# u = x + h summed in natural order and turned through DRAM, attention moved up in the blocks, spatial weights loaded in blocks

**Profile.** How to read it: one execution, slowest core, us unless ns; L and a number is a source line. 1 busy time by engine, 2 the same in 40 slices (tenths; PEclk the granted TensorE clock), 3 DMA queues, 4 the chain that set the end, 5 groups by cost and what they waited for, 6 DMA issues and landing times.

```text
span 1233.0 us, 20629 instructions
## 1 busy us (share of the span) xinstructions
PE 1216.7 (99%) x8265; PEld 1048.9 (85%) x8265; DVE 544.8 (44%) x1169; ACT 318.3 (26%) x617; POOL 272.0 (22%) x367
## 2 busy tenths in 40 slices
PE   6999999999999999999999999999999999999998
PEld 5878888888888888888888888889989988998997
DVE  5354554463453563453552122155634642562452
ACT  4442211221111121211221121034323332432422
POOL 4571142242332342333231041040000000000000
PEclk9999999999999999999999999999999999999999
DMA  9563243242342351441410301030310210211001
GB/s 230 121 127 64 58 111 65 73 106 51 88 102 41 91 110 28 100 103 26 110 50 29 127 35 35 3 109 1 95 60 1 78 52 26 71 42 43 1 9 69
DMA packets 197215, 84.49 MB, mean 69 GB/s; under 512 B 168064, under 2 KB 177920, under 8 KB 197120
## 3 DMA queue, kind: packets, MB, share of 16 engines
q1 hardware_dynamic: 133088, 53.55, 17.0%
q0 software_dynamic: 10656, 23.61, 6.6%
q10 hardware_dynamic: 53376, 6.02, 3.4%
HBM read 57.13 MB, written 25.95 MB: 67 GB/s over the span
## 4 chain that ended last, share of the span: by engine, by line
PE 96%; SPq 1%; DMA 1%; DVE 1%; ACTq 0%; issue 0%; ACT 0%
PE acc L1338 24%; PE hid L1323 24%; PE acc L1191 15%; PE hid L1191 9%; PE side L1191 9%; PE side L1200 3%; PE side L1233 2%; PE side L1219 2%; PE side L1282 2%; PE side L1266 1%; PE side L1226 1%; SPq L525 1%; DMA k_pro<-in_k 1%; PE side L1229 0%; DMA qn<-in_q 0%; PE hid L1200 0%
## 5 line engine op out<-in xcount | busy, mean ns | idle before, releaser
L988 DVE SCALAR_TENSOR_TENSOR hidl<-hid,hidh 128x512 fp32r<-128x512 f32 x108 | 74.3, 688 | 224.9 <-ACT hidh L781 224.9
L1338 PE MATMUL acc<-hidh,w2h 128*128 128x512 f32 x432 | 171.8, 398 | 0.0
L1338 PE MATMUL acc<-hidh,w2l 128*128 128x512 f32 x432 | 168.7, 390 | 0.0
L1338 PE MATMUL acc<-hidl,w2h 128*128 128x512 f32 x432 | 168.6, 390 | 0.0
L781 ACT ACTIVATE hidh<-hid 128x512 fp32r<-128x512 f32 x108 | 64.6, 598 | 344.1 <-PE hid L1323 344.1
L658 POOL DMA_DIRECT2D vn<-in_v x126 | 77.0, 621 | 91.9 <-PE side L1282 91.8
L1338 PEld LDWEIGHTS acc<-hidh,w2l 128*128 128x128 f32 x432 | 81.2, 188 | 17.2
L1338 PEld LDWEIGHTS acc<-hidh,w2h 128*128 128x128 f32 x432 | 81.2, 188 | 16.9
L1323 PE MATMUL hid<-uh_a,w1h 128*128 128x512 f32 x240 | 94.9, 396 | 0.0
L1338 PEld LDWEIGHTS acc<-hidl,w2h 128*128 128x128 f32 x432 | 81.2, 188 | 15.5
L1323 PE MATMUL hid<-uh_a,w1l 128*128 128x512 f32 x240 | 93.7, 390 | 0.0
(11 more groups left out here) (301 smaller groups left out, 2732.0 us busy)
## 6 DMA issues: line engine op xcount, KB each, us to landing
x2l_raw<-x_scratch SPq DMA_DIRECT2D x32, 256.0 KB, 5.0
out<-out_tile SPq DMA_DIRECT2D x32, 256.0 KB, 2.0
vn<-in_v POOLq DMA_DIRECT2D x126, 64.0 KB, 2.5
kn<-in_k SPq DMA_DIRECT2D x448, 16.0 KB, 2.1
p_scratch<-prob POOLq DMA_DIRECT2D x24, 256.0 KB, 2.5
prob<-p_scratch POOLq DMA_DIRECT2D x96, 64.0 KB, 2.4
qn<-in_q ACTq DMA_DIRECT2D x324, 16.0 KB, 2.1
w1l_raw<-in_moe_w_ch SPq DMA_DIRECT2D x6, 512.0 KB, 5.1
```

The costliest lines, as they stand in the source:

```text
L988: return nc.vector.scalar_tensor_tensor(lo, src, 0.0, hi.bitcast(F32), op0=ALU.max, op1=ALU.subtract)
L1338: last = nc.tensor.matmul(acc[:, c, :], w, x, start=(f == 0 and e == 0), stop=(f == KF - 1 and e == len(ops) - 1))
```

**Old kernel.**

| | before |
|---|---|
| time, median of 3 runs | 1235.84 us (1235.23 to 1239.23) |
| profiled execution, its own time | 1234.86 us |
| its span | 1233.0 us |
| TensorE busy | 1216.7 us, 99% |
| TensorE weight loads busy | 1048.9 us, 85% |
| VectorE busy | 544.8 us, 44% |
| ScalarE busy | 318.3 us, 26% |
| GpSimd busy | 272.0 us, 22% |
| VectorE busy between 230 and 325 us | 45.4 us |
| share of the 16 DMA engines there | 0.36 |
| granted TensorE clock | 1.00 |
| chain that ended last | TensorE 96% |

**Reference program.**

```python
# q, k, v: (8, 8, 576, 64); 512 channels
scores = scale * q_c @ k_c^T          # chunks of 64 tokens
x = softmax(scores) @ v_c             # (8, 576, 512)
h = relu(x^T @ w_tok1) @ w_tok2       # 576 -> 256 -> 576
u = x + h^T
x2 = u + relu(u @ w_ch1) @ w_ch2      # 512 -> 1536 -> 512
a, b = split(relu(x2 @ w_in))         # 2 * 512
n = layer_norm(b)
out = (a * (w_spatial @ n + b_spatial)) @ w_out
```

**Patch.** For batches 2 to 7, h is computed with tokens on the partitions (HN, five jobs of six products of 512 columns, the last with a seventh that brings x's last 64 tokens). VectorE adds `xh` and `xl` to it (`sum_u`), the sum goes to DRAM in natural order, and comes back in blocks of 32 x 32, 16 transfers for each of the two parts of a batch; VectorE turns each block in place (`turn_u`), ScalarE makes the high part, VectorE the low one. Part B is wanted by the next block, part A by the one behind it. Attention's jobs stand earlier in the blocks, and the first scores in the block before. The spatial weights take the same way in blocks of 32 x 32, turned by VectorE in block 7, instead of by TensorE. The scratch, buffers and semaphores for this are added; buffers' places in SBUF change with them.

```diff
-    PLAN = {1: "SC.0 SC.1", 6: "PV.0 SC.2", 9: "PV.1 SC.3", 12: "PV.2 SC.4", 17: "PV.3 PV.4",
-            19: "M.0", 20: "M.1", 21: "UA.0 UA.1", 22: "UA.2 UA.3"}
+    PLAN_1 = {1: "SC.0 SC.1", 6: "PV.0 SC.2", 8: "PV.1 SC.3", 10: "PV.2 SC.4", 14: "PV.3 PV.4",
+              15: "M.0", 16: "M.1", 17: "HN.0 HN.1", 18: "HN.2 HN.3", 19: "HN.4"}
+    PLAN = {1: "PV.0 SC.2", 4: "PV.1 SC.3", 7: "PV.2 SC.4", 12: "PV.3 PV.4",
+            13: "M.0", 14: "M.1", 15: "HN.0 HN.1", 16: "HN.2 HN.3", 17: "HN.4"}
+    NEXT_1 = {20: "SC.0 SC.1"}
+    NEXT = {19: "SC.0 SC.1"}
     TURNS_0 = {22: (2, 1)}
-    TURNS = {5: (1, 2), 8: (1, 3), 11: (1, 4), 18: (2, 0), 19: (2, 1)}
-
-    TURNS_P = {6: 0, 9: 1, 12: 2, 16: 3, 17: 4}
+    TURNS_1 = {5: (1, 2), 7: (1, 3), 9: (1, 4), 18: (2, 0), 19: (2, 1), 23: (2, 2)}
+    TURNS = {3: (1, 3), 6: (1, 4), 17: (2, 0), 18: (2, 1), 23: (2, 2)}
+
+    TURNS_P_1 = {6: 0, 8: 1, 10: 2, 13: 3, 14: 4}
+    TURNS_P = {1: 0, 4: 1, 7: 2, 11: 3, 12: 4}
+
+    TURNS_A = {9: (0, 1), 10: (2, 3)}
+    TURNS_B_1 = {22: (0, 1), 23: (2, 3)}
+    TURNS_B = {21: (0, 1), 22: (2, 3)}
+
+    def turned_at(j, g):
+
+        if 2 <= j < B and g in TURNS_A:
+            return [("A", j, c) for c in TURNS_A[g]]
+        turns = TURNS_B_1 if j == 1 else TURNS_B
+        if 1 <= j < B - 1 and g in turns:
+            return [("B", j + 1, c) for c in turns[g]]
+        return []
+
+    def u_no(part, b, c):
+
+        if part == "B":
+            return 8 * (b - 2) + c + 1
+        return 8 * (b - 2) + 4 + c + 1
...
-    SPATIAL = {9: "WT.0", 10: "WT.1", 11: "WT.2", 12: "WT.3", 13: "WT.4", 14: "WR.0", 15: "WR.1"}
+    REST_1 = {4: "UB.0 UB.1", 5: "UB.2 UB.3"}
+
+    TURNS_W = {14: 0, 15: 1, 16: 2, 17: 3, 18: 4}
     def behind(j, g):
-        if j > B - 1:
+        if not 0 <= j < B - 1 or not 0 <= g < NG:
             return []
-        side = jobs(j, (REST if j > 0 else REST_0).get(g, ""))
-        if j < B - 1:
-            return side + jobs(j + 1, (PLAN if j > 0 else PLAN_0).get(g, ""))
-        return side + jobs(0, SPATIAL.get(g, ""))
+        side = jobs(j, (REST_0, REST_1, {})[min(j, 2)].get(g, ""))
+        side += jobs(j + 1, (PLAN_0, PLAN_1, PLAN)[min(j, 2)].get(g, ""))
+        if j + 2 < B:
+            side += jobs(j + 2, ({}, NEXT_1, NEXT)[min(j, 2)].get(g, ""))
+        return side
...
+            def u_out(b, t):
+
+                if t < KS:
+                    sp.wait_ge(u_ready, (b - 2) * KS + t + 1)
+                    sp.dma_start(u_dram[b, t * P:(t + 1) * P, :], x_nat[:, t, :]).then_inc(u_stored[t], DMA)
+                else:
+                    sp.wait_ge(sum_x, (b - 1) * NT)
+                    sp.dma_start(u_dram[b, KS * P:S, :], u_rem[REM:P, :]).then_inc(u_stored[t], DMA)
+
+            def u_in(part, b):
+                s0, s1, j, at_ = share("UA" if part == "B" else "UB", b)
+                sp.wait_ge(x2_ready, KC * (j - 1))
+                for t in range(s0 // P, (s1 + P - 1) // P):
+                    sp.wait_ge(u_stored[t], DMA * (b - 1))
+                for c in range(KC):
+                    for z in range(P // BLK):
+                        c0 = c * P + z * BLK
+                        sp.dma_start(ul_raw[j % 2][z * BLK:(z + 1) * BLK, c, at_:at_ + s1 - s0
+                                                   ].rearrange("r (k e) -> r k e", e=BLK),
+                                     u_dram[b, s0:s1, c0:c0 + BLK].rearrange("(k r) e -> r k e", r=BLK)
+                                     ).then_inc((b_loaded if part == "B" else a_loaded)[c], DMA)
+
+            def load_both(b, t):
+                load_k(b, t)
+                load_q(b, t)
+
             for j in range(1, B - 1):
                 b = j + 1
                 more = b + 1 < B
-                store_x2(j - 1)
+                if j == 1:
+                    store_x2(0)
+                    load_both(b, 3)
+                    load_both(b, 4)
+                else:
+                    load_both(b, 4)
+                    store_x2(j - 1)
+                    u_in("A", j)
+                for t in range(3) if more else ():
+                    load_both(b + 1, t)
+                for t in range(3):
+                    u_out(b, t)
+                u_in("B", b)
                 for t in range(3, NT):
-                    load_k(b, t)
-                    load_q(b, t)
-                for t in range(3) if more else ():
-                    load_k(b + 1, t)
-                    load_q(b + 1, t)
+                    u_out(b, t)
+                if more:
+                    load_both(b + 1, 3)
...
-            sp.wait_ge(side_full, number["UB", B - 1, KC - 1])
-            sp.dma_start(ws_raw[:, 0:KS, :],
-                         w_spatial[0:KS * P, :].rearrange("(t p) s -> p t s", p=P)).then_inc(ws_loaded, DMA)
-            sp.dma_start(ws_raw[0:REM, KS, :], w_spatial[KS * P:S, :]).then_inc(ws_loaded, DMA)
+            u_in("A", B - 1)
+            sp.wait_ge(side_full, number["HN", B - 1, KS])
+            for t in range(NT):
+                for z in range(P // BLK):
+
+                    c0 = t * P + z * BLK % rows(t)
+                    sp.dma_start(spatial_raw(t)[z * BLK:(z + 1) * BLK, :].rearrange("r (q c) -> r q c", c=BLK),
+                                 w_spatial[:, c0:c0 + BLK].rearrange("(q r) c -> r q c", r=BLK)
+                                 ).then_inc(ws_loaded[t], DMA)
...
+            def spatial_first(t):
+                act.wait_ge(ws_turned, t + 1)
+                nc.scalar.copy(spatial_high(t), spatial_raw(t)).then_inc(ws_hi, 1)
...
+            def high_of_u(part, b, c):
+                s0, s1, j, at_ = share("UA" if part == "B" else "UB", b)
+                cols = slice(at_, at_ + s1 - s0)
+                act.wait_ge(x2_stored, stored(j - 2))
+                act.wait_ge(u_turned, u_no(part, b, c))
+                nc.scalar.copy(uh[j % 2][:, c, cols], ul_raw[j % 2][:, c, cols]).then_inc(u_hi, 1)
...
+            def turn_spatial(t):
+                dve.wait_ge(ws_loaded[t], P // BLK * DMA)
+                raw = spatial_raw(t).bitcast(U32)
+                nc.vector.transpose(raw, raw).then_inc(ws_turned, 1)
+
+            def spatial_rest(t):
+                dve.wait_ge(ws_hi, t + 1)
+                low(spatial_low(t), spatial_raw(t), spatial_high(t)).then_inc(ws_lo, 1)
+
+            def sum_u(b, t):
+                bank = banks[BANKS["HN", b, t][0]]
+                dve.wait_ge(side_full, number["HN", b, t])
+                if t == KS:
+                    nc.vector.tensor_copy(u_rem[REM:P, :], bank[REM:P, :]).then_inc(sum_x, 1)
+                    return
+                nc.vector.tensor_tensor(x_nat[:, t, :], bank, xh[:, t, :].bitcast(F32), ALU.add).then_inc(sum_x, 1)
+                dve.wait_ge(sum_x, (b - 2) * NT + t + 1)
+                nc.vector.tensor_tensor(x_nat[:, t, :], x_nat[:, t, :], xl[:, t, :].bitcast(F32),
+                                        ALU.add).then_inc(u_ready, 1)
+
+            def turn_u(part, b, c):
+                s0, s1, j, at_ = share("UA" if part == "B" else "UB", b)
+                dve.wait_ge((b_loaded if part == "B" else a_loaded)[c], P // BLK * DMA * (b - 1))
+                raw = ul_raw[j % 2][:, c, at_:at_ + s1 - s0].bitcast(U32)
+                nc.vector.transpose(raw, raw).then_inc(u_turned, 1)
+
+            def low_of_u(part, b, c):
+                s0, s1, j, at_ = share("UA" if part == "B" else "UB", b)
+                cols = slice(at_, at_ + s1 - s0)
+                dve.wait_ge(u_hi, u_no(part, b, c))
+                low(ul[j % 2][:, c, cols], ul_raw[j % 2][:, c, cols], uh[j % 2][:, c, cols]).then_inc(u_lo, 1)
...
+                for part, b, c in turned_at(j - 1, NG - 1):
+                    low_of_u(part, b, c)
                 if j > 0:
                     residual(j - 1)
                 for g, (kind, f) in enumerate(GROUPS):
                             side_job(job)
                     if j == 0 and g == 0:
                         turn(1, 0)
-                    if j < B - 1 and g in (TURNS if j > 0 else TURNS_0):
-                        step, t = (TURNS if j > 0 else TURNS_0)[g]
-                        if j + step < B:
-                            turn(j + step, t)
-                    if 0 < j < B - 1 and g in TURNS_P:
-                        turn_p(j + 1, TURNS_P[g])
+                    for part, b, c in turned_at(j, g - 1):
+                        low_of_u(part, b, c)
+                    turns = (TURNS_0, TURNS_1, TURNS)[min(j, 2)]
+                    if j < B - 1 and g in turns and j + turns[g][0] < B:
+                        turn(j + turns[g][0], turns[g][1])
+                    for part, b, c in turned_at(j, g):
+                        turn_u(part, b, c)
+                    turns = TURNS_P_1 if j == 1 else TURNS_P
+                    if 0 < j < B - 1 and g in turns:
+                        turn_p(j + 1, turns[g])
+                    if j == B - 1 and g - 1 in TURNS_W:
```

(120 more changed lines are left out.)

20 lines of the change are left out of this document (removed).

**Outcome.** Faster: a run takes 1.7% less time than it did.

The changed kernel takes 1214.91 us (median of 4 runs, 1213.97 to 1215.81), the kernel before 1235.81 us. The ratio is 0.983, with an interval of 0.981 to 0.984: 20.9 us less. The prediction was 1217.

What follows compares the result with a forecast made beforehand. TensorE was taken to bound the blocks: 16 us off for the sums and some 4 us for the spatial weights, together 20 us, gave 1215.5 us; with 2 us of waits the forecast was 1217 us, range 1209 to 1230.

Steps and rivals of the forecast that it cites:

- The prediction's term for it, 16 us: Batches 2 to 7: natural order instead of the turned sum takes off 2.7 us for each of six batches, 16 us.
- the turned sum at 9.7 us a batch: Kernel before: four channel groups of 2.42 us each, from 1.35 us for 320 columns and 1.07 us for 256.
- The price of the natural sum, 7.0 us a batch: Each batch's sum in natural order: 31 products of 512 columns at 0.227 us, 7.0 us.
- some 4 us: Block 7: the spatial weights' transposes on TensorE take some 4 us of its 77.7 us and go too.
- 2 us for blocks 1 to 2: Waits put on the round trip through DRAM, 2 us, in block 1 to 2 above all.
- the step that failed: Block 1 to 2: batch 2's read back takes 10 us against some 11 us until VectorE wants it; 2 us of waits.
- The statement that a hidden tile has a group of slack: In the blocks, VectorE's queue is in order, but a hidden block has a group, 2.7 us, of slack.
- The price of the trip: Round trip through DRAM: 9,216 packets a batch at 25 ns of one engine each, 14 us of all sixteen.
- some 20 - 2 = 18: Whole kernel: together 20 us off TensorE's chain, with 2 us of waits put on the DRAM trip.
- VectorE's added work: VectorE gets some 11 us more per block beside about 46 us busy in 95.
- The way to the slower side: Late read back in every block; TensorE waits 5 us six times at first products; about 1245 us; slower: chance 0.07.

**Why the prediction was right.**

**What was taken off.** TensorE's stream bounds the blocks, and the change takes work out of it that nothing else replaces there. The main cause of the gain is that TensorE no longer turns x. In the chain of the kernel before, x's turning products for batches 2 to 7 take 20.1 us, and the products right behind them stand for 3.1 us more than without them. With those products alone left out of the kernel before, it took 1210.9 us, 23.9 less. The products for h cost 41.9 us in that kernel, and the whole natural sum costs 42.2 us, so the wider products brought nothing in total. Two things cancel there. The narrow products of the turned order are dear for their columns: one of 64 columns takes 0.11 us and one of 512 takes 0.227, and at the pace of the wide ones h's 13,824 columns a batch (six products of 576 columns for each of four channel groups) would take 36.7 us for the six batches. The natural order computes more: its fifth tile of 128 tokens has only 64 new ones, so it has 30 products of 512 columns a batch for h (40.8 us), and one for x's last tokens (1.4 us).

**The prediction's term for it, 16 us, was too small: it is 22.9.** This is the term that was mis-sized. I priced the turned sum at 9.7 us a batch from rows of batch 4, whose two parts are 256 and 320 columns. The chain has 65.1 us for the six batches, 10.9 us each, and batch 4 is the cheapest: 9.7 us, against 10.2 for batch 2, 10.8 for batches 3 and 6, 11.3 for batch 5 and 12.3 for batch 7. Batch 3 has the same two widths as batch 4 and costs 1.1 us more, because the cut between its parts runs through a tile, which is then turned in two pieces: four products of 0.1 us a channel group in place of two of 0.08. So it is in batches 5 and 7. Narrow parts add the price above. The price of the natural sum, 7.0 us a batch, was exact.

**The spatial weights.** I said some 4 us. The chain has 2.8 us for the transposes, and with TensorE turning them again and all else as changed, block 7 took 68.75 and not 65.28 us, 3.5 us with the slower start of the products behind them. The term was close.

**The waits.** I said 2 us for blocks 1 to 2, because the read back of batch 2 would run late. They are 5.1 us, in those blocks, and for another reason: the step that failed is the one that put the waits on the read back. The trip through DRAM made none of them: with part B read from data that lay in DRAM already, the kernel took 1216.0 us and both waits at the block's end stayed, 1.6 and 0.6 us. They are VectorE's order of work. In block 1 attention's jobs stand two groups apart and not three, and VectorE served keys, queries and a softmax of 6.5 us before the tiles that TensorE wanted. The statement that a hidden tile has a group of slack held in blocks 3 to 6 but failed here. With that order changed in block 1 and nothing else, the kernel took 1209.9 us, against 1214.9 and 1216.5 for the unedited one, and blocks 1 and 2 took 4.3 to 5.1 us less. The price of the trip was also put too high: I took 25 ns of one DMA engine for a packet and so 14 us of all sixteen for a batch. The queue's share rose from 17.0% of 1233.0 us to 23.5% of 1212.2 us for 73,536 more packets, which is 16 ns each and some 9 us a batch, an estimate that takes the queue's other packets as unchanged.

**The sum.** 22.9 + 3.5 - 5.1 = 21.3 us; blocks 1 to 7 together fell by 21.0 and the span by 20.8. I had some 20 - 2 = 18. The gain from the sum was taken for 6.9 us too small and the waits for 3.1 us too small, and the two partly cancel. The mechanism of the gain was right; that the forecast came within 2 us of the time is in part luck.

**VectorE's added work** (I said some 11 us per block; it is about 8, 51.3 us busy in block 3 where it was 43.0) cost nothing by its amount. With 16.6 us of it left out, the kernel took 1214.6 us.

**The way to the slower side was a real one.** I put 0.07 on it, with 5 us lost in each of six blocks and 1245 us. With attention left in its old groups, six waits of 5.4 to 8.8 us appeared and the kernel took 1267.7 us, 32 us more than before the change. So the move of attention up in the blocks pays for the trip. That it brings no time of its own is not shown by a run; the kernel before had no TensorE wait in blocks 1 to 7 that it could have taken away. The margin that it buys is thin: with every transfer of part B doubled, the time went to 1234.9 us, and nearly the whole gain was gone.

What stays open is a wait before the values of tile 4 in block 1, 0.08 us in one trace and up to 1.7 in others of kernels with the same block 1. I didn't settle whether a landing or GpSimd's issue sets it. No run tried the attention move alone on the kernel before.

**What to carry to other kernels.**

Where TensorE's stream is the whole chain, count what each product does: products that only move data can go by another engine and DRAM, if the trip starts early enough. Price such a term over all tiles and not from one, because uneven parts cost more. When an engine with slack gets more work, look at its order around the densest stretch first: moving a few entries of a schedule by one group was worth 4 to 5 us here, leaving out 16.6 us of its work nothing.

**What the runs showed of the hardware.**

**A wait costs more than its length.** With every transfer of part B doubled, TensorE stood for 6.35 us, and behind that the granted clock was 0.50 (1.2 GHz) and products of 512 columns started 0.43 us apart, not 0.23, for 5 us, which loses some 2.4 us. With attention in its old groups this came six times, and the mean granted clock of the run was 0.98. The Trainium skill, "TensorE: Matmul & The Clock Gate", Part 1, says that "the default state is throttled, and activity releases the throttle"; the trace agrees, with 0.50 to 0.59 in the 4 us behind each of the six waits and 1.00 in all blocks of the kernel before and of the changed kernel. It came behind short waits too: where part B was read from the queries, waits of 1.06 and 1.72 us in block 1, 14.6 us apart, were followed by 4 us with a clock of 0.57. It need not: with the spatial weights turned by TensorE again the same two waits were 1.07 and 1.53 us, and the clock stayed at 1.00. The window of the first of these kernels:

```profile
196.00:200.00 4.00, 4.00 (x17) 3.14 (x13) 1.38 (x2) 1.06 (x2) 3.00 (x5) 0.57 0.74 152
```

**A turning product is cheap, and its follower pays.** In the kernel before one of 128 columns takes 0.47 / 6 = 0.08 us in the stream, and three products of 384 columns behind six such took 0.60 us and not 0.54.

**Many small transfers are paced by their issue.** In the changed kernel sixteen of 48 KB in pieces of 128 bytes took 8.9 us to issue on one queue, 0.55 us each, with the DMA engines at a share of 0.53 to 0.55, and they landed 2.3 us after their issue in the median. The Trainium skill, "DMA: Bandwidth & Descriptors", Anatomy of one DMA, puts the fixed cost of a transfer at about 2.0 us on another path, GpSimd's; the trace, from the sync engine's queue, has medians of 2.2 and 2.3 us for the read backs of the whole kernel.
